# Delta-rule attention: beta on the columns of the triangular system, and the queries' state product in one piece

### What is the reference?

```python
# B, H, S, D = 4, 8, 768, 48
k_n = k / (np.linalg.norm(k, axis=-1, keepdims=True) + 1e-06)
state = np.zeros((B, H, D, D))
for t in range(S):
    kt, vt, bt = k_n[:, :, t], v[:, :, t], beta[:, :, t, None]
    y[:, :, t] = einsum('bhd,bhde->bhe', q[:, :, t], state)
    v_old = einsum('bhde,bhd->bhe', state, kt)
    state = state + bt[:, :, :, None] * einsum('bhd,bhe->bhde', kt, vt - v_old)
x = y.transpose(0, 2, 1, 3).reshape(B * S, H * D)
x = moe2(moe(x))     # dense layer, then the routed experts
```

### Which lines change?

Beta moves from the rows to the columns of the system: the Gram product is of the normalised keys with themselves and with the queries, and its eviction multiplies by the mask and by beta of each row. So only kn is transposed and copied. The eviction becomes one instruction a head with a scalar for each partition. The values are scaled by a constant alone, and the state's keys take beta through a second set of scales. The queries' state product of both batches is issued as one piece of 32 matmuls, with the halves of the second batch's output swapped, so that the four matmuls of a pair use four (row, column) halves of the array.

```diff
         beta = sb("beta", [128, NS, G * H])
-        betar = sb("betar", [128, NS, G * H])
-        nrm = sb("nrm", [128, 5, G * H])
+        nrm = sb("nrm", [128, 7, G * H])
         kn = sb("kn", [128, G * PAIRS, 2, HALF])
-        kb = sb("kb", [128, G * PAIRS, 2, HALF])
-        kqT = sb("kqT", [128, 2, G * PAIRS, 3, 128])
+        kqT = sb("kqT", [128, 2, G * PAIRS, 2, 128])
...
         def kT_bank(s, j):
-            return 2 + j % 2 if s else (0, 1, 6, 7)[j]
+            return 2 + j if s else j
...
         # sync: store(s)
-                        sp.dma_start(xT[tile].rearrange("(a h d) t -> h d a t", h=2, d=D)[hh], yT[HALF * hh:HALF * hh + D, g]).then_inc(xT_stored, 16)
+                        sp.dma_start(xT[tile].rearrange("(a h d) t -> h d a t", h=2, d=D)[hh ^ g], yT[HALF * hh:HALF * hh + D, g]).then_inc(xT_stored, 16)
...
         # gpsimd
-            def normalised(s, dst):
+            def normalised(s, dst, row):
                 return nc.gpsimd.tensor_tensor(dst, kraw[:, s % 3, :].rearrange("p (a h d) -> p a h d", h=2, d=D),
-                                               per_head(nrm[:, 3 + s % 2, :]), ALU.mult)
+                                               per_head(nrm[:, row + s % 2, :]), ALU.mult)
...
             def keys(s):
                 pool.wait_ge(norm_done, s + 1)
                 if s >= 1:
-                    pool.wait_ge(kT_ready, s * 4)
-                normalised(s, kn[:, :, :, 0:D]).then_inc(kn_done, 1)
-                pool.wait_ge(kn_done, s + 1)
-                nc.gpsimd.tensor_tensor(kb[:, :, :, 0:D], kn[:, :, :, 0:D], per_head(beta[:, s, :]), ALU.mult).then_inc(kb_done, 1)
+                    pool.wait_ge(kT_ready, s * 2)
+                normalised(s, kn[:, :, :, 0:D], 3).then_inc(kn_done, 1)
...
             def state_keys(s):
-                normalised(s, kst[:, s % 2].rearrange("p (a h) d -> p a h d", h=2)).then_inc(kst_done, 1)
+                pool.wait_ge(keys_scaled, s + 1)
+                normalised(s, kst[:, s % 2].rearrange("p (a h) d -> p a h d", h=2), 5).then_inc(kst_done, 1)
...
             def values(s):
-                nc.gpsimd.tensor_tensor(bv[:].rearrange("p (h d) -> p h d", d=D), vraw[:, s % 2, :].rearrange("p (h d) -> p h d", d=D),
-                                        betar[:, s, :].unsqueeze(2).broadcast_to([128, G * H, D]), ALU.mult).then_inc(bv_done, 1)
+                nc.gpsimd.tensor_scalar(bv[:], vraw[:, s % 2, :], RES, None, ALU.mult).then_inc(bv_done, 1)
...
         # scalar: kT_copy(s, half)
-                for j in range(2 * half, 2 * half + 2):
-                    act.wait_ge(kT_ready, s * 4 + j + 1)
-                    nc.scalar.activation(kqT[:, s % 2, 2 * j:2 * j + 2, 0:2, :],
-                                         bank[:, kT_bank(s, j), :].rearrange("p (a k t) -> p a k t", a=2, k=2), ACT.Copy).then_inc(kT_out, 1)
+                act.wait_ge(kT_ready, s * 2 + half + 1)
+                nc.scalar.activation(kqT[:, s % 2, PAIRS * half:PAIRS * half + PAIRS, 0, :],
+                                     bank[:, kT_bank(s, half), :].rearrange("p (a t) -> p a t", t=C), ACT.Copy).then_inc(kT_out, 1)
...
         # vector: inverse_norms(s)
                 nc.vector.reciprocal(inv, nrm[:, 2, :]).then_inc(norm_done, 1)
+                dve.wait_ge(norm_done, s + 1)
+                if s == 0:
+                    dve.wait_ge(beta_loaded, 16)
+                nc.vector.tensor_tensor(nrm[:, 5 + s % 2, :], inv, beta[:, s, :], ALU.mult).then_inc(keys_scaled, 1)
...
         # vector: gram(s, part)
                 for hh in range(2):
-                    h0 = H * g + 2 * a0 + hh
                     dve.wait_ge(gram_ready, s * 8 + 2 * part + hh + 1)
-                    nc.vector.tensor_tensor(aq[:, 0:2 + w:1 + w, h0:h0 + 3:2, :].rearrange("p k a t -> p a k t"),
-                                            bank[:, gram_bank(s, part, hh), :].rearrange("p (a k t) -> p a k t", a=2, k=2),
-                                            cf[:, 256:512].rearrange("p (k t) -> p k t", k=2).unsqueeze(1).broadcast_to([128, 2, 2, 128]),
-                                            ALU.mult).then_inc(gram_out, 1)
+                    for a in range(2):
+                        h = H * g + 2 * (a0 + a) + hh
+                        last = nc.vector.scalar_tensor_tensor(aq[:, 0:2 + w:1 + w, h, :], bank[:, gram_bank(s, part, hh), 256 * a:256 * a + 256].rearrange("p (k t) -> p k t", k=2),
+                                                              beta[:, s, h:h + 1], cf[:, 256:512].rearrange("p (k t) -> p k t", k=2), ALU.mult, ALU.mult)
+                    last.then_inc(gram_out, 1)
...
         # tensor
             def kT(s, half):
-                pe.wait_ge(kb_done, s + 1)
-                for j in range(2 * half, 2 * half + 2):
-                    if s >= 1 and j >= 2:
-                        pe.wait_ge(kT_out, s * 4 + j - 1)
-                    elif s >= 1:
-                        pe.wait_ge(baseT_out, s * G - G + j + 1)
-                    for a in range(2):
-                        for k, src in enumerate((kn, kb)):
-                            last = nc.tensor.transpose(bank[:, kT_bank(s, j), (2 * a + k) * 128:(2 * a + k + 1) * 128],
-                                                       src[:, 2 * j + a].rearrange("p h d -> p (h d)"), ident)
-                    last.then_inc(kT_ready, 1)
+                pe.wait_ge(kn_done, s + 1)
+                if s >= 1:
+                    pe.wait_ge(baseT_out, s * G - G + half + 1)
+                for a in range(PAIRS):
+                    last = nc.tensor.transpose(bank[:, kT_bank(s, half), C * a:C * a + C], kn[:, PAIRS * half + a].rearrange("p h d -> p (h d)"), ident)
+                last.then_inc(kT_ready, 1)
...
             def gram(s, part):
-                        last = mm(bank[:, gram_bank(s, part, hh), 256 * a:256 * a + 256], kqT[rows, u, pair, 0, :], kqT[rows, u, pair, 1:3, :], start=True, stop=True)
+                        last = mm(bank[:, gram_bank(s, part, hh), 256 * a:256 * a + 256], kqT[rows, u, pair, 0, :], kqT[rows, u, pair, :, :], start=True, stop=True)
...
             def ks(s):
-                            last = mm(bank[:, 6 + g, D * h:D * h + D], kqT[rows, u, PAIRS * g + a, 1, :], st[rows, u, PAIRS * g + a, :], start=True, stop=True)
+                            last = mm(bank[:, 6 + g, D * h:D * h + D], kqT[rows, u, PAIRS * g + a, 0, :], st[rows, u, PAIRS * g + a, :], start=True, stop=True)
...
-            def out_state(s, g):
-                pe.wait_ge(x1_out, s * G + g + 1)
+            def out_state(s):
+                pe.wait_ge(x1_out, s * G + G)
                 if lives_on(s):
-                    pe.wait_ge(stn_out, s * G + g + 1)
+                    pe.wait_ge(stn_out, s * G + G)
                 pe.wait_ge(qT_loaded, s * 32 + 32)
                 for a in range(PAIRS):
-                    for hh in range(2):
-                        rows = slice(HALF * hh, HALF * hh + D)
-                        mm(bank[rows, 6 + g, C * a:C * a + C], st[rows, s % 2, PAIRS * g + a, :], qT[rows, PAIRS * g + a, :],
-                           start=a == 0, stop=False, skip_group_check=True)
+                    for g in range(G):
+                        for hh in range(2):
+                            rows, dst = slice(HALF * hh, HALF * hh + D), HALF * (hh ^ g)
+                            mm(bank[dst:dst + D, 6 + g, C * a:C * a + C], st[rows, s % 2, PAIRS * g + a, :], qT[rows, PAIRS * g + a, :],
+                               start=a == 0, stop=False, skip_group_check=True)
...
             def out(s, g):
-                        last = mm(bank[HALF * hh:HALF * hh + D, 6 + g, C * a:C * a + C], x1[:, DM * g + D * h:DM * g + D * h + D], aq[:, 1 + s % 3, H * g + h, :],
+                        dst = HALF * (hh ^ g)
+                        last = mm(bank[dst:dst + D, 6 + g, C * a:C * a + C], x1[:, DM * g + D * h:DM * g + D * h + D], aq[:, 1 + s % 3, H * g + h, :],
                                   start=False, stop=True, skip_group_check=True)
...
             # order of the queue in one turn t
                 merge_y(t, 4)
-                out_state(t - 1, 0)
+                out_state(t - 1)
                 gram(t + 1, 3)
                 merge_p(t, 4)
                 out(t - 1, 0)
                 merge_y(t, 5)
                 base(t + 1, 0)
-                out_state(t - 1, 1)
                 merge_p(t, 5)
                 out(t - 1, 1)
```

More of the change, by code:

```diff
@@ L104, in attention @@
         ksq_done, sum_done, root_done, newton, norm_done = (sem(n) for n in ("ksq_done", "sum_done", "root_done", "newton", "norm_done"))
-        kn_done, kb_done, bv_done, kst_done = (sem(n) for n in ("kn_done", "kb_done", "bv_done", "kst_done"))
+        kn_done, keys_scaled, bv_done, kst_done = (sem(n) for n in ("kn_done", "keys_scaled", "bv_done", "kst_done"))
         kT_ready, kT_out, gram_ready, gram_out = (sem(n) for n in ("kT_ready", "kT_out", "gram_ready", "gram_out"))
@@ L173, in load_q @@
```

(15 more changed lines are left out.)

### Where does the old version spend its time?

One profiled execution on the slowest core, in us unless ns is written; L12 is line 12 of the kernel. 1 busy time (PEld: TensorE's weight loads), 2 busy tenths in 40 slices (PEclk: granted clock), 3 DMA queues, 4 the chain that ended last, 5 costly groups with the idle time before them and its releaser, 6 DMA issues. The chain is left out here.

```text
span 1031.6 us, 24856 instructions
## 1 busy us (share of the span) xinstructions
PE 951.0 (92%) x9363; PEld 806.4 (78%) x9364; DVE 577.3 (56%) x1097; ACT 490.1 (48%) x874; POOL 282.2 (27%) x263
## 2 busy tenths in 40 slices
PE   5899999999998899999999999999951799999996
PEld 3688888888887688888888888888840588889886
DVE  6677777777764576545545445454435334544443
ACT  4577777777766465444434444344420223333331
POOL 5766666666661000000000000000000222233332
PEclk9899999999999899999999999999985899999999
DMA  5122232332213696675665756756559886771250
GB/s 147 48 53 81 79 82 80 78 83 79 66 30 91 196 313 244 215 245 183 229 229 198 247 199 211 244 183 229 203 194 390 321 291 252 279 276 37 92 218 13
DMA packets 97276, 178.72 MB, mean 173 GB/s; under 512 B 7866, under 2 KB 66546, under 8 KB 97200
## 3 DMA queue, kind: packets, MB, share of 16 engines
q1 hardware_dynamic: 93968, 170.33, 48.8%
q0 software_dynamic: 2944, 6.75, 2.0%
q10 hardware_dynamic: 288, 0.56, 0.1%
HBM read 111.09 MB, written 68.92 MB: 174 GB/s over the span
## 5 line engine op out<-in xcount | busy, mean ns | idle before, releaser
L974 DVE TENSOR_TENSOR g<-r 128x512 f32<-128x512 f32 x96 | 66.5, 692 | 177.4 <-ACT r L912 177.1
L912 ACT ACTIVATE r<-bank_d 128x512 f32<-128x512 f32 x96 | 57.4, 598 | 211.4 <-PE bank_d L1023 211.4
L1377 POOL MEMSET xg<- 128x393 f32 x1 | 0.4, 428 | 455.3 <-POOLq L767 455.3
L463 DVE TENSOR_TENSOR yh<-bank_a,ch 128x512 f16<-128x512 f32 x144 | 92.5, 683 | 47.6 <-PE bank_a L591 47.4
L1021 PE MATMUL bank_d<-xh,wi_l 128*128 128x512 f32 x288 | 114.9, 399 | 4.1 <-DVE wi_l L956 4.0
L1021 PE MATMUL bank_d<-gh,wo_l 128*128 128x512 f32 x288 | 113.0, 392 | 0.0
L1022 PE MATMUL bank_d<-xl,wi_h 128*128 128x512 f32 x288 | 112.8, 392 | 0.0
L1023 PE MATMUL bank_d<-xh,wi_h 128*128 128x512 f32 x288 | 112.6, 391 | 0.0
L1022 PE MATMUL bank_d<-gl,wo_h 128*128 128x512 f32 x288 | 112.3, 390 | 0.0
L1023 PE MATMUL bank_d<-gh,wo_h 128*128 128x512 f32 x288 | 112.2, 390 | 0.0
L338 ACT ACTIVATE P<-bank_a 128x512 f16<-128x512 f32 x120 | 65.5, 600 | 61.6 <-PE bank_a L609 61.6
(11 more groups left out here) (182 smaller groups left out, 2131.9 us busy)
## 6 DMA issues: line engine op xcount, KB each, us to landing
er<-w SPq DMA_DIRECT2D x48, 512.0 KB, 5.1
w_high<-eh SPq DMA_DIRECT2D x48, 512.0 KB, 2.6
w_low<-el SPq DMA_DIRECT2D x48, 512.0 KB, 3.7
w1h<-w_high SPq DMA_DIRECT2D x8, 1536.0 KB, 6.6
w1l<-w_low SPq DMA_DIRECT2D x8, 1536.0 KB, 10.4
w2h<-w_high SPq DMA_DIRECT2D x8, 1536.0 KB, 14.4
w2l<-w_low SPq DMA_DIRECT2D x8, 1536.0 KB, 18.8
x_rows<-row SPq DMA_DIRECT2D x24, 196.5 KB, 3.3
```

The costliest lines, as they stand in the source:

```text
L463: nc.vector.tensor_tensor(even(heads(yh[:, l - 1], g), l), packed(g, l), even(ch[:, l + 1, :].unsqueeze(1), l).broadcast_to([128, H, C // ...
L912: nc.scalar.activation(r[:, f % 2], bank[:, f % 4, :], ACT.Relu).then_inc(r_done, 1)
L974: nc.vector.tensor_tensor(g[:, f % 2], r[:, f % 2], r[:, f % 2], ALU.mult).then_inc(g_done, 1)
```

### How fast was the old version?

| | before |
|---|---|
| time, median of 3 runs | 1032.2 us (1031.87 to 1033.67) |
| the profiled execution's own time, its span | 1033.44 us, 1031.6 us |
| TensorE busy, whole span | 951.0 us (92%) |
| stretch of steady steps, 35 to 300 us: TensorE, VectorE, ScalarE, GpSimd busy | 258.38, 194.91, 185.74, 179.10 of 265 us |
| granted TensorE clock there | 1.00 |
| first 35 us: TensorE busy, clock | 22.25 us, 0.85 |
| last steps, 300 to 346 us: TensorE busy, clock | 38.38 us, 0.89 |
| start of one state product of the keys and of the next (PE L635) | 153.82 and 179.52 us |

### What was predicted before the run?

TensorE's matmul queue plus short eviction waits was taken to bound a step. 0.45 + 0.2 + 0.35 - 0.2 = 0.8 us a step, 9 us over eleven steps, less perhaps 1: 8 us, so 1024 us, between 1018.5 and 1031.

### What happened to the run time?

The edit cost 1.8% of the run time.

The changed kernel takes 1050.55 us (median, 1047.63 to 1056.78) beside 1032.68 us of the kernel before, now the median of four runs: a ratio of 1.0182, 95% interval 1.0158 to 1.0205. It is slower by 1.8%, where 1024 us and a gain were forecast.

The account below looks back on a forecast made before the run.

Parts of the forecast that it names:

- one small multiplication more: VectorE, each step: an added small multiplication, counted with the split Gram evictions within 0.1 to 0.2 us a step given back.
- the price of the Gram evictions: VectorE: four of 256 take about 1.4 us, two of 512 1.29; next Gram part waits, 0.1 to 0.2 us a step lost.
- The state product in one piece: TensorE, queries' state product: four quadrants overlap twice as well, 32 matmuls in about 1.1 us; about 0.35 us a step counts.
- The strongest way to the other side: Four quadrants overlap no better: 2.16 us lump in Gram eviction chain costs about 1.1 us a step; about 1035 us; slower 0.14.
- a gain of 0.45 + 0.2: Eight of sixteen transposes removed: TensorE's second half gains 0.45 us a step, one ScalarE copy less 0.2 us more.

### Why was the prediction wrong?

**The main cause.** The changed kernel is 17.9 us slower than the kernel before because a new VectorE instruction of 0.18 us, the product of beta and the inverse norms, was put between two that had followed each other. GpSimd's normalisation of the keys (1.47 us) then starts 0.05 us ahead of VectorE's second base product (an elementwise product of two SBUF tiles that TensorE transposes next) instead of behind it, and the base product stands still until GpSimd has ended: 1.98 us instead of 0.63. TensorE waits 1.13 us a step for it. This is called the lockout below. With the small product moved behind the base product the kernel took 1031.75 us, with GpSimd held back until the base product had ended 1033.25 us, against 1050.55 us: either takes off 17 to 19 us. The small product of beta alone, added to the kernel before, cost 11.5 us (1044.74 beside 1033.22).

**What stands still.** The instructions that stretch beside GpSimd read two operands from SBUF: the base product, a step of the inverse norms in the changed kernel (0.70 us where the next of the same form takes 0.17), and in the run with the small product moved that product itself (1.44 us instead of 0.18). The Gram evictions read PSUM, one SBUF mask and a scalar for each partition, and all 192 of the changed kernel lie between 473 and 486 ns, whatever GpSimd did. The page "SBUF — State Buffer" of the Trainium skill (section "SBUF: two separate sides") states this rule: a VectorE instruction with two SBUF inputs and a GpSimd instruction that reads SBUF exclude each other, and the one that starts first has the shared ports to its end. This trace agrees, with 1.98 us beside 0.63 us.

**The step that failed** is the one that took the product of beta as "one small multiplication more", within the 0.1 to 0.2 us a step that it gave back for all of VectorE's added work. Its own time is small (0.18 us). The prediction looked at the length of what was added, and not at which instruction of another engine is released just before it.

**The second step that failed** is the price of the Gram evictions, VectorE's masked moves out of PSUM, now one instruction a head. The prediction took two lengths, drew a line through them (1.4 us for four of 256 elements) and gave back 0.1 to 0.2 us a step. Four take 1.66 us, 0.37 above the two of 512, and TensorE then waits 0.66 and 0.31 us ahead of two of the four Gram parts of a step. Alone in the kernel before they cost 1.2 us a step (25.7 to 26.9) and 14.3 us in all. This step would have spoilt the forecast without the lockout too: with the small product moved, the kernel gained 1.5 us (1031.75 beside 1033.22) where 8 us were forecast. The page "VectorE: DVE Perf Modes" of the Trainium skill (section "The TRN2 errata — SBUF-src ops pay a fixed extra latency per instruction") advises tiles of 512 elements or more, because each instruction with an SBUF source pays a fixed part. This trace agrees that half the elements take more than half the time, 478 ns for 256 beside 684 ns for 512, but the two are instructions of different form (the split one takes a scalar too) and read PSUM beside SBUF, so the fixed part alone is not shown.

**The steps that held.** The state product in one piece doubled its rate (32 matmuls in 1.09 us), and alone it made a step 0.4 us shorter (forecast 0.35) and the kernel 4.7 us faster (1028.51 beside 1033.22). The strongest way to the other side, that four quadrants overlap no better than two, did not come. The transposes were not tried alone. With the lockout gone a step takes 25.8 us beside 25.7 before; as -0.43 for the piece, +1.16 for the evictions and x for the rest must give +0.11, x is about -0.6, where a gain of 0.45 + 0.2 was forecast. That is worked out on the assumption that the parts add, and not shown.

**The sum.** Forecast was a step 0.8 us shorter, over eleven steps. In the changed kernel the first state product of the keys starts at 54.0 us (before 51.1), 2.8 us late, behind a wait of 1.74 us for the base product, and eleven steps later the changed kernel is 18.5 us behind (346.84 beside 328.38). With the small product moved the first starts at 50.8 us and the steps take 25.8 us. In the changed kernel they take 26.9 to 27.0, 1.1 more, which is the wait of 1.13 us, and two of them 28.9. In these two the clock is lower as well: the granted clock is 0.50 from 56 to 62 us and from 192 to 198 us, right after TensorE had waited 1.74 and 1.12 us, and the state product behind each of these waits takes 3.11 us instead of 2.26. TensorE in the second of them:

```profile
190.18 0.61 PE L564 MATMUL bank_a<-ch,PT 128*128 128x128 f16 x8 [1.12 <-DVE PT L449]
190.71 3.11 PE L626 MATMUL bank_a<-st,kqT 48*128 48x48 f32 x32
```

The lockout so costs twice, by the wait and by the lower clock after some of the waits. With the small product added to the kernel before, the waits for the base product came to 4.5 us of the 11.5 us lost, and five of ten steps had the lower clock, which made each about 0.85 us longer. Why only some of the waits were followed by the lower clock stays open. The lockout is not needed for it: with the small product moved, the clock fell twice as well, to 0.52 at 288 us and 0.50 at 314 us, after waits of 0.24 and 0.73 us.

### What carries over to other kernels?

When a change puts even a tiny instruction into a queue, list which engines are released by the instruction ahead of it and what they then hold: the order of two starts 0.05 us apart decided 17 to 19 us here. A VectorE instruction with two SBUF operands, beside a GpSimd instruction that reads SBUF too, is such a pair; let the one that the critical path waits for go first, by the order of the queue or by a wait on GpSimd. And price a split instruction by a measured row of the same form, since a line through longer ones left out 0.26 us of the 0.37 us that the split added to four evictions here.

### What did the runs show of the hardware?

GpSimd's scaling of the values by a constant, which the change put in place of a product of two tensors, was the dearer of the two: 2129 ns for 128x768 as a tensor-scalar instruction, where the tensor-tensor form took 1479 ns. GpSimd in the changed kernel, 35 to 300 us:

```profile
L255 POOL TENSOR_SCALAR bv<-vraw 128x768 f32<-128x768 f32 x10 | 21.3, 2129 | 0.8
```

and the kernel before, 100 to 300 us:

```profile
L258 POOL TENSOR_TENSOR bv<-vraw,betar 128x768 f32<-128x768 f32 x8 | 11.8, 1479 | 0.0
```

TensorE's clock fell to half (0.50, the level of 1.2 GHz) for some 6 us in the midst of the steady steps, after a wait of 1.12 us; the kernel before had 1.00 there throughout. It shows in the stretches of the changed kernel:

```profile
192.00:194.00 2.00, 2.00 (x21) 1.91 (x22) 0.07 (x1) 0.00 (x0) 2.00 (x1) 0.50 0.35 91
194.00:196.00 2.00, 2.00 (x34) 2.00 (x32) 1.69 (x4) 1.48 (x4) 2.00 (x2) 0.50 0.04 8
196.00:198.00 2.00, 2.00 (x34) 1.94 (x33) 1.41 (x2) 1.83 (x4) 1.92 (x3) 0.50 0.21 17
```
